# Expert rows loaded one item further ahead, with nine places for output rows and three for h as read

## The chip, the cores and the metric

The kernel runs on one core of one Trainium2 chip. The metric is the device time of one execution in microseconds (us). Three runs of the kernel before took 938.18, 938.24 and 940.92 us; the median is 938.24 us.

## The reference

Three stages are computed in float32. The first is a linear attention with a complex decay over 4 batches, 8 heads, 768 steps and a head size of 48; its output is read as 3072 rows of 384. The second, which is the one that matters here, is a mixture of experts with 8 experts, each row going to the one with the highest logit:

```python
for e in range(E):                      # E = 8
    xe = x[expert_idx == e]             # rows of 384
    h = np.maximum(xe @ w1[e], 0.0)     # 384 -> 1024
    out[expert_idx == e] = gate_w[expert_idx == e, None] * (h @ w2[e])   # 1024 -> 384
```

The third is a small network on all 3072 rows: `((x @ w1) * (x @ w2)) @ w3 @ w_out`, in which the kernel folds `w3 @ w_out` into one matrix beforehand.

## The kernel before, in words

The engines are TensorE (PE), VectorE (DVE), ScalarE (ACT), GpSimd (POOL) and SyncE (SP). Each has its own instruction stream, written out by hand, and they wait for each other by semaphores. The order of the work is thus the order of the calls in each engine's part.

The attention stage takes about the first 345 us. It scatters each row, with its gate and its number, into a DRAM tensor `x_by_expert`, sorted by expert. The expert stage runs from there to about 635 us. It has `NS` = 31 items (`NT` + `E` - 1); an item is a block of 128 rows of one expert, and tables made on the chip (`tab`, `par`, `src_i`, `dst_i`) say which expert and which rows. The last stage follows, dense on PE until the end.

One item i goes through these steps, and the items overlap:

- **Load (SP, `load_rows`, L566 to L574).** Four DMAs bring the 128 x 384 values of x into one of `XR` = 3 buffers `xb`, and a fifth brings gate and number into columns 384 to 387 of one of `FR` = 8 places `f_in`. SP first waits until DVE has turned the item that had the buffer before (`tx_done`), and until the output rows that had the place before are stored (`y_stored`).
- **Turn x (DVE, `turn_x`, L1712)** into PSUM; **high half (ACT, `copy_xt`, L1211)** and **low half (DVE, `lower_xt`, L1726)** go to `f_xt`, because each float32 product is made of three terms of a high and a low part.
- **Up (PE, `up`, L2067):** 9 matmuls per half of h, 18 in all, with the expert's w1.
- **Turn h (DVE, `turn_h`, L1720)** into `hb`; **write h (ACT, `write_h`, L1226)** to a DRAM tensor `h_turned` with `HD` = 3 places; **read h (SP, `read_h`, L581)** in four DMAs into one of `HR` = 4 places `hr`, in another order of rows. Before it, SP waits for the relu that read that place last, and for the write.
- **Relu (ACT, `relu_h`, L1219)** from `hr` into PSUM, **high half (ACT, `copy_ht`, L1233)** and **low half (DVE, `lower_ht`, L1732)** into `f_ht`.
- **Down (PE, `down`, L2081)**, 24 matmuls with the expert's w2, then **scaling by the gate (DVE, `copy_y`, L1704)** into columns 0 to 383 of the item's place in `f_in`, and the **store (ACT, `store_rows`, L1205)** to `y_dense`.

SP's order in the expert stage is: loads 0 to 2, then for each i the load of item i+3 and the read of h of item i. PE does `up(i)`, then `down(i-3)` (`LAG` = 3). DVE's step i, L1754 to L1763, is, without its conditions:

```python
copy_y(i - LAG - 1); lower_ht(i - LAG); turn_h(i); lower_xt(i + 1); turn_x(i + 2)
```

and ACT's step i, L1255 to L1266, likewise:

```python
copy_ht(i - LAG); copy_xt(i + 1); write_h(i); store_rows(i - LAG - 1); relu_h(i - LAG + 1)
```

In steps 18 to 22 ACT also issues the first loads of the last stage's rows (`load_first_x2`, L1246). POOL loads each expert's weights and splits them into high and low parts in a ring of two (L789, L791), and at the end splits the folded matrix into `wfold_half` (L913). `wfold_half` lies over `hb` and `hr`, so POOL waits for all 62 halves of relu before.

Of the kernel before, what the change touches and what calls it, by code (L numbers as in the profile page):

```python
# [5 lines left out]
def bass_attention_moe_mlp(nc, q, k_in, v, a_re, a_im, w_gate, w1, w2, m1, m2, m3, m_out, out):  # L6
# [8 lines left out]
    P = 128  # L15
# [4 lines left out]
    DM = H * D  # L20
# [36 lines left out]
    with ctx:  # L57
# [6 lines left out]
        def take(n):  # L64
            at = top[0]
            top[0] += n
            assert top[0] <= TOTAL, top[0]
            return at
# [5 lines left out]
        def cols(at, n):  # L74
            return arena[:, at:at + n]
# [133 lines left out]

        FR = 8  # L210
        XR = 3
# [13 lines left out]
        f_ht = [tensor_at(f"f_ht_{y}", half_at + 2 * DM + y * F, F, fp32r).rearrange("p (j t) -> p j t", j=FC) for y in range(2)]  # L225
        f_in = cols(take(F + 6 * XW), F + 6 * XW)[:, 0:FR * XW].rearrange("p (r w) -> p r w", r=FR)
        assert FR * XW <= F + 6 * XW
        align()
# [6 lines left out]
        wh_at = take(2 * NJ * DM)  # L235
        HR, HD = 4, 3
        hb = [cols(wh_at + i * F, F) for i in range(2)]
        hr = [cols(wh_at + (2 + i) * F, F) for i in range(HR)]
        assert (2 + HR) * F <= 2 * NJ * DM and F == NQ * 2 * P
        xb = [cols(turn_at, DM), cols(row_sel_at, DM), cols(take(DM), DM)]  # L240
# [272 lines left out]
        def _(sp):  # L513
# [52 lines left out]
            def load_rows(i):  # L566
                sp.wait_ge(tx_done, i - XR + 1)
                if i >= FR:
                    sp.wait_ge(y_stored, 16 * (i - FR + 1))
                row = sp.value_load(src_i[0:1, i:i + 1], min_val=0, max_val=E * CAP - P)  # L570
                for x in range(NQ):
                    sp.dma_start(x_blocks(i, x), xs_d[bass.ds(row, P), x * QW:(x + 1) * QW].rearrange("(g t) w -> t g w", t=QP)  # L572
                                 ).then_inc(xin_ready[i % XR], 16)
                sp.dma_start(f_in[:, i % FR, DM:XW], xs_d[bass.ds(row, P), DM:XW]).then_inc(xin_ready[i % XR], 16)  # L574

# [79 lines left out]
            for i in range(XR):  # L655
                row = sp.value_load(src_i[0:1, i:i + 1], min_val=0, max_val=E * CAP - P)
                for x in range(NQ):
                    sp.dma_start(x_blocks(i, x), xs_d[bass.ds(row, P), x * QW:(x + 1) * QW].rearrange("(g t) w -> t g w", t=QP)
                                 ).then_inc(xin_ready[i], 16)
                sp.dma_start(f_in[:, i, DM:XW], xs_d[bass.ds(row, P), DM:XW]).then_inc(xin_ready[i], 16)  # L660
            for i in range(NS):
                if i + XR < NS:
                    load_rows(i + XR)
                read_h(i)
# [12 lines left out]
        def _(pool):  # L677
# [233 lines left out]
            pool.wait_ge(w_loaded[0], 32 * E + 16)  # L911
            pool.wait_ge(relu_done, 2 * NS)
            split(wfold_half[0], wfold_half[1], wfold_sb, wfold_split, 0)  # L913

# [20 lines left out]
        def _(act):  # L935
# [264 lines left out]
            def store_rows(i):  # L1200
                row = act.value_load(dst_i[0:1, i:i + 1], min_val=0, max_val=(NS - 1) * P)
                act.wait_ge(fy_copied, i + 1)
                if i:
                    act.wait_ge(y_stored, 16 * i)
                act.dma_start(ys_d[bass.ds(row, P), :], f_in[:, i % FR]).then_inc(y_stored, 16)  # L1205

# [102 lines left out]
        def _(dve):  # L1309
# [392 lines left out]
            def copy_y(i):  # L1702
                dve.wait_ge(fy_done, i + 1)
                V.tensor_scalar(f_in[:, i % FR, 0:DM], psum[:, 5, 0:DM], f_in[:, i % FR, GATE_COL:GATE_COL + 1], None,  # L1704
                                ALU.mult).then_inc(fy_copied, 1)
# [450 lines left out]
```

## Time and profile before

| what | value |
|---|---|
| median of three runs | 938.24 us |
| the profiled execution | 936.44 us |
| its span | 934.5 us |
| PE busy | 871.3 us (93% of the span) |
| DVE busy | 485.2 us (52%) |
| ACT busy | 414.9 us (44%) |
| POOL busy | 415.3 us (44%) |
| mean granted TensorE clock | 0.987 of full speed |

The span goes from the first to the last instruction of one profiled execution; the profiled execution's own time has 1.94 us more around it. Busy time of PE counts matmuls with modelled ends. The chain of work that ended last, followed back, runs for 70% of the span over PE, and 5% of it are DMAs. In a line of a timeline, the bracket at the end gives how long the engine was idle before, and what ended that; "issue" means that nothing the profile shows ended it. A line that begins with an engine's name and q (SPq) is the issuing of DMAs by that engine's sequencer.

### The profile page before, as it was taken

To read this page: it belongs to the slowest core of one execution; us is meant where nothing else is said; L and a number is where in the kernel's file an instruction comes from. 1 tells how busy PE (TensorE), PEld (TensorE's weight loads), DVE (VectorE), ACT (ScalarE), POOL (GpSimd) and SP (SyncE) were. 2 spreads that over 40 slices of the span, in tenths; PEclk is the share of its full clock that TensorE was granted. 3 is DMA by queue.
4 is the path that set the end of the run, shared out by engine and by line. 5 is a ranking of instruction groups with operands and counts; after the bars stand their busy time and mean duration, and the time that the engine had idled before them with its cause. 6 is when DMAs were issued, how large, how long until landed. Compare 5 with 4: busy or idle time off the path is not lost.

```text
span 934.5 us, 17993 instructions
## 1 busy us (share of the span) xinstructions
PE 871.3 (93%) x6386; PEld 769.0 (82%) x6386; DVE 485.2 (52%) x805; ACT 414.9 (44%) x633; POOL 415.3 (44%) x265
## 2 busy tenths in 40 slices
PE   1879999989999997999999999979999999999997
PEld 1668988978988765899999798878989888898987
DVE  4978898988967243555554445622314141413230
ACT  5789889979773521223333232322213131313221
POOL 7556456567554356866598586440000101010101
PEclk9989999999999999999999999989999999999999
DMA  9714534634374248998989998632201002000000
GB/s 238 154 27 87 111 78 88 135 89 96 74 221 185 99 157 280 284 292 262 308 261 280 293 285 243 224 114 43 51 18 40 30 6 63 0 34 1 34 1 34
DMA packets 206666, 124.31 MB, mean 133 GB/s; under 512 B 168592, under 2 KB 192544, under 8 KB 206320
## 3 DMA queue, kind: packets, MB, share of 16 engines
q1 hardware_dynamic: 183328, 61.49, 28.0%
q0 software_dynamic: 10096, 36.23, 11.6%
q10 hardware_dynamic: 13152, 25.38, 7.2%
q8 instruction: 58, 0.95, 0.4%
q14 instruction: 32, 0.26, 0.1%
HBM read 88.00 MB, written 35.06 MB: 132 GB/s over the span
## 4 chain that ended last, share of the span: by engine, by line
PE 70%; ACT 7%; DVE 6%; issue 5%; DMA 5%; POOL 4%; SPq 2%; ACTq 0%; DVEq 0%; POOLq 0%
PE psum L2108 21%; PE psum L2081 11%; PE psum L2120 11%; PE psum L2067 9%; PE psum L468 3%; PE psum L1974 3%; PE psum L1906 3%; DMA arena<-x_by_expert 3%; PE psum L1932 2%; DMA h_turned<-arena 2%; PE psum L1924 2%; PE psum L1943 1%; PE psum L1889 1%; DMA y_dense<-arena 1%; SPq L572 1%
## 5 line engine op out<-in xcount | busy, mean ns | idle before, releaser
L2108 PE MATMUL psum<-x2t,ring 128*128 128x512 f32 x864 | 197.4, 389 | 0.7 <-DVE arena L1704 0.7
L2108 PEld LDWEIGHTS psum<-x2t,ring 128*128 128x128 f32 x864 | 162.0, 188 | 34.4 <-DVE arena L1704 1.0
L2081 PE MATMUL psum<-ring,f_ht 128*128 x744 | 138.3, 341 | 8.8 <-DVE f_ht L1732 8.8
L927 POOL DMA_INDIRECT out_dram<-arena x24 | 23.2, 966 | 275.1 <-ACT arena L1297 268.2
L2081 PEld LDWEIGHTS psum<-ring,f_ht 128*128 128x128 f32 x744 | 132.9, 192 | 13.4 <-issue 11.5
L2067 PE MATMUL psum<-ring,f_xt 128*128 x558 | 133.6, 393 | 6.4 <-DVE f_xt L1726 3.1
L1785 DVE TENSOR_TENSOR ab_f<-psum,a_sb 128x512 f32<-128x512 f32 x48 | 33.2, 691 | 193.4 <-ACT a_sb L1287 193.4
L2067 PEld LDWEIGHTS psum<-ring,f_xt 128*128 128x128 f32 x558 | 104.0, 188 | 29.6 <-issue 8.9
L2120 PE MATMUL psum<-wfold_half,ab 128*128 128x384 f32 x576 | 101.0, 334 | 0.0
L2120 PEld LDWEIGHTS psum<-wfold_half,ab 128*128 128x128 f32 x576 | 100.2, 188 | 0.5
L1287 ACT COPY a_sb<-psum 128x512 f32<-128x512 f32 x48 | 28.2, 587 | 154.4 <-PE psum L2108 146.1
L468 PE MATMUL psum<-arena 128*128 128x128 f32 x512 | 70.8, 287 | 27.6 <-DVE arena L1319 19.2
L791 POOL TENSOR_TENSOR ring<-stage,ring 128x3072 fp32r<-128x3072 f32 x14 | 95.5, 6820 | 1.2
L468 PEld LDWEIGHTS psum<-arena 128*128 128x128 f32 x512 | 58.8, 147 | 34.5 <-POOL arena L719 19.2
L1219 ACT ACTIVATE psum<-arena 128x512 f32<-128x512 f32 x62 | 34.8, 594 | 66.8 <-issue 47.0
L1720 DVE STREAM_TRANSPOSE arena<-psum 128x512 f32<-128x512 f32 x62 | 43.7, 710 | 38.6 <-PE psum L2067 36.9
L789 POOL CAST ring<-stage 128x3072 fp32r<-128x3072 f32 x14 | 38.5, 2749 | 48.1 <-PE psum L2067 30.3
L1211 ACT CAST f_xt<-psum 128x384 fp32r<-128x384 f32 x31 | 14.9, 480 | 97.4 <-PE psum L2067 93.6
L1712 DVE STREAM_TRANSPOSE psum<-arena 128x384 f32<-128x384 f32 x31 | 22.2, 716 | 62.6 <-DMA arena<-x_by_expert 61.1
L764 POOL TENSOR_TENSOR arena<-arena 128x512 f32<-128x512 f32 x24 | 31.2, 1301 | 52.0 <-DVE arena L1375 45.2
L1906 PE MATMUL psum<-arena 64*128 64x128 f32 x768 | 50.7, 283 | 1.3 <-POOL arena L765 1.3
L1906 PEld LDWEIGHTS psum<-arena 64*128 64x128 f32 x768 | 46.1, 192 | 3.9 <-POOL arena L765 1.7
(186 smaller groups left out, 1418.1 us busy)
## 6 DMA issues: line engine op xcount, KB each, us to landing
stage<-in_moe_w_dram POOLq DMA_DIRECT2D x28, 768.0 KB, 8.3
h_turned<-arena ACTq DMA_DIRECT2D x31, 512.0 KB, 5.9
arena<-h_turned SPq DMA_DIRECT2D x124, 128.0 KB, 4.0
y_dense<-arena ACTq DMA_DIRECT2D x31, 194.0 KB, 5.1
arena<-x_by_expert SPq DMA_DIRECT2D x124, 48.0 KB, 5.2
arena<-in_a_re_dram SPq DMA_DIRECT2D x24, 192.0 KB, 3.9
arena<-in_a_im_dram SPq DMA_DIRECT2D x24, 192.0 KB, 3.8
arena<-in_q_dram SPq DMA_DIRECT2D x24, 192.0 KB, 3.0
```

The source lines that it names most:

```text
L468: return nc.tensor.transpose(psum[:, bank, c0:c0 + P], src, ident)
L764: nc.gpsimd.tensor_tensor(qt[0][:, i], src, cs[n % 2][:, i], ALU.mult)
L789: nc.gpsimd.tensor_copy(hi, src).then_inc(done, 1)
L791: nc.gpsimd.tensor_tensor(lo, src, hi.bitcast(fp32), ALU.subtract).then_inc(done, 1)
L1219: nc.scalar.activation(psum[:, 3 + half, :].rearrange("p (j s t) -> p j s t", j=4, s=NQ), rows[:, 4 * half:4 * half + 4], ACT.Relu).then_i ...
L1720: V.transpose(hb[i % 2][:, half * BANK:(half + 1) * BANK].rearrange("p (q j t) -> p q j t", q=2, j=FC), psum[:, 1 + half, :].rearrange("p ...
L1785: V.tensor_tensor(ab_f[:, j % 2], psum[:, second_bank(n, j), :], a_sb[:, j % 2], ALU.mult).then_inc(ab_ready, 1)
L1906: last = mm(psum[:, A_BANK + r, g * P:(g + 1) * P], kt[y][r0:r0 + HB, i, g, :], qt[y][r0:r0 + HB, i, g, :], start=(y == 0), stop=(y == 1))
L2067: last = mm(psum[:, 1 + half, :], f_xt[x][:, kc, :], w1_ring[y][:, bass.ds(pr, 1), at:at + BANK].rearrange("p o f -> p (o f)"), start=(kc ...
L2081: last = mm(psum[:, 5, 0:DM], f_ht[x][:, j, :], w2_ring[y][:, bass.ds(pr, 1), j * DM:(j + 1) * DM].rearrange("p o c -> p (o c)"), start=(j ...
L2108: last = mm(psum[:, bank, :], m_half[m][x][:, kc, j * P:(j + 1) * P], x2t[y][:, kc, :], start=(kc == 0 and x + y == 0), stop=(kc == KC - 1 ...
L2120: last = mm(psum[:, 6 + t % 2, 0:DM], ab[x][:, j, t * P:(t + 1) * P], wfold_half[y][:, j, :], start=(j == 0 and x + y == 0), stop=(j == NJ ...
```

## The change

Load 3 is issued ahead of the loop, and in the loop load i+4 stands in the place of load i+3, in front of the read of h of item i. The number of places for output rows goes from 8 to 9, so that load i+4 still waits for the store of item i-5. The ninth place is taken from the places for h as read, which go from 4 to 3: it lies behind them in the same stretch of memory, where `wfold_half` is written later, so POOL waits for 27 stores as well before it splits. `f_in` becomes a list of nine pieces, and its uses are rewritten accordingly.

```diff
--- before.py
+++ after.py
@@ -207,7 +207,7 @@
         stage = [tensor_at(f"stage_{i}", stage_at + i * W, W, fp32) for i in range(2)]
         m_raw = [tensor_at(f"m_raw_{i}", stage_at + i * W, W, fp32) for i in range(2)]
 
-        FR = 8
+        FR = 9
         XR = 3
         QP = 32
         NQ = P // QP
@@ -223,8 +223,8 @@
         half_at = take(2 * (DM + F))
         f_xt = [tensor_at(f"f_xt_{y}", half_at + y * DM, DM, fp32r).rearrange("p (k t) -> p k t", k=KC) for y in range(2)]
         f_ht = [tensor_at(f"f_ht_{y}", half_at + 2 * DM + y * F, F, fp32r).rearrange("p (j t) -> p j t", j=FC) for y in range(2)]
-        f_in = cols(take(F + 6 * XW), F + 6 * XW)[:, 0:FR * XW].rearrange("p (r w) -> p r w", r=FR)
-        assert FR * XW <= F + 6 * XW
+        f_in_at = take(F + 6 * XW)
+        assert 8 * XW <= F + 6 * XW
         align()
         x2_at = take(8 * XW)
         x2 = cols(x2_at, 8 * DM).rearrange("p (b g w) -> p b g w", b=2, w=QW)
@@ -233,10 +233,11 @@
         x2t_at = take(2 * KC * BANK)
         x2t = [tensor_at(f"x2t_{y}", x2t_at + y * KC * BANK, KC * BANK, fp32r).rearrange("p (k t) -> p k t", k=KC) for y in range(2)]
         wh_at = take(2 * NJ * DM)
-        HR, HD = 4, 3
+        HR, HD = 3, 3
         hb = [cols(wh_at + i * F, F) for i in range(2)]
         hr = [cols(wh_at + (2 + i) * F, F) for i in range(HR)]
-        assert (2 + HR) * F <= 2 * NJ * DM and F == NQ * 2 * P
+        f_in = [cols(at, XW) for at in [f_in_at + r * XW for r in range(8)] + [wh_at + (2 + HR) * F]]
+        assert len(f_in) == FR and (2 + HR) * F + XW <= 2 * NJ * DM and F == NQ * 2 * P
         xb = [cols(turn_at, DM), cols(row_sel_at, DM), cols(take(DM), DM)]
         ids_f = cols(take(2 * NT), 2 * NT).rearrange("p (t w) -> p t w", w=2)
         m3_early, m3t_early, mo_early, fo_at = fold_place(fold_at, EARLY)
@@ -571,7 +572,7 @@
                 for x in range(NQ):
                     sp.dma_start(x_blocks(i, x), xs_d[bass.ds(row, P), x * QW:(x + 1) * QW].rearrange("(g t) w -> t g w", t=QP)
                                  ).then_inc(xin_ready[i % XR], 16)
-                sp.dma_start(f_in[:, i % FR, DM:XW], xs_d[bass.ds(row, P), DM:XW]).then_inc(xin_ready[i % XR], 16)
+                sp.dma_start(f_in[i % FR][:, DM:XW], xs_d[bass.ds(row, P), DM:XW]).then_inc(xin_ready[i % XR], 16)
 
             def read_h(i):
                 if i >= HR:
@@ -657,10 +658,11 @@
                 for x in range(NQ):
                     sp.dma_start(x_blocks(i, x), xs_d[bass.ds(row, P), x * QW:(x + 1) * QW].rearrange("(g t) w -> t g w", t=QP)
                                  ).then_inc(xin_ready[i], 16)
-                sp.dma_start(f_in[:, i, DM:XW], xs_d[bass.ds(row, P), DM:XW]).then_inc(xin_ready[i], 16)
+                sp.dma_start(f_in[i][:, DM:XW], xs_d[bass.ds(row, P), DM:XW]).then_inc(xin_ready[i], 16)
+            load_rows(XR)
             for i in range(NS):
-                if i + XR < NS:
-                    load_rows(i + XR)
+                if i + XR + 1 < NS:
+                    load_rows(i + XR + 1)
                 read_h(i)
 
             for n in range(1, NB):
@@ -910,6 +912,7 @@
             nc.gpsimd.dma_start(wfold_sb, wfold_d.rearrange("(i p) c -> p i c", p=P)).then_inc(w_loaded[0], 16)
             pool.wait_ge(w_loaded[0], 32 * E + 16)
             pool.wait_ge(relu_done, 2 * NS)
+            pool.wait_ge(y_stored, 16 * (FR * (NS // FR)))
             split(wfold_half[0], wfold_half[1], wfold_sb, wfold_split, 0)
 
 
@@ -1202,7 +1205,7 @@
                 act.wait_ge(fy_copied, i + 1)
                 if i:
                     act.wait_ge(y_stored, 16 * i)
-                act.dma_start(ys_d[bass.ds(row, P), :], f_in[:, i % FR]).then_inc(y_stored, 16)
+                act.dma_start(ys_d[bass.ds(row, P), :], f_in[i % FR]).then_inc(y_stored, 16)
 
             def copy_xt(i):
                 act.wait_ge(tx_done, i + 1)
@@ -1701,7 +1704,7 @@
 
             def copy_y(i):
                 dve.wait_ge(fy_done, i + 1)
-                V.tensor_scalar(f_in[:, i % FR, 0:DM], psum[:, 5, 0:DM], f_in[:, i % FR, GATE_COL:GATE_COL + 1], None,
+                V.tensor_scalar(f_in[i % FR][:, 0:DM], psum[:, 5, 0:DM], f_in[i % FR][:, GATE_COL:GATE_COL + 1], None,
                                 ALU.mult).then_inc(fy_copied, 1)
 
             def turn_x(i):
```

## Rows read from the trace of the kernel before

**Rows 1.** Waits that ended during the expert stage, 340 to 640 us

```profile
DVE psum L1712 <- DMA arena<-x_by_expert: 61.1, 20, 9.1
...
PE psum L2081 <- DVE f_ht L1732: 8.8, 6, 2.4
```

**Rows 2.** Engine windows: start:end, length, busy of each engine, PEclk, DMA share, GB/s

```profile
389.00:513.50 124.50, 124.50 (x632) 113.34 (x631) 66.32 (x105) 40.08 (x75) 91.04 (x33) 1.00 0.91 278
513.50:533.10 19.60, 17.29 (x86) 14.81 (x85) 9.52 (x17) 6.04 (x12) 8.50 (x5) 1.00 1.04 316
```

**Rows 3.** Timeline of PE, steady part: start us, us, then what (idle before <-releaser)

```profile
505.19 4.28 PE L2067 MATMUL psum<-ring,f_xt 128*128 x18
...
513.49 4.28 PE L2067 MATMUL psum<-ring,f_xt 128*128 x18
518.62 4.42 PE L2081 MATMUL psum<-ring,f_ht 128*128 x24 [0.84 <-DVE f_ht L1732]
522.88 4.28 PE L2067 MATMUL psum<-ring,f_xt 128*128 x18
527.88 4.43 PE L2081 MATMUL psum<-ring,f_ht 128*128 x24 [0.72 <-DVE f_ht L1732]
533.06 4.39 PE L2067 MATMUL psum<-ring,f_xt 128*128 x18 [0.75 <-issue]
537.29 4.35 PE L2081 MATMUL psum<-ring,f_ht 128*128 x24
...
558.09 4.28 PE L2067 MATMUL psum<-ring,f_xt 128*128 x18
563.02 4.43 PE L2081 MATMUL psum<-ring,f_ht 128*128 x24 [0.65 <-DVE f_ht L1732]
567.43 4.35 PE L2067 MATMUL psum<-ring,f_xt 128*128 x18
```

**Rows 4.** Timeline of DVE, the three transposes of x behind which PE waited

```profile
515.87 0.70 DVE L1712 STREAM_TRANSPOSE psum<-arena 128x384 f32<-128x384 f32 x1 [5.20 <-DMA arena<-x_by_expert]
...
525.06 0.71 DVE L1712 STREAM_TRANSPOSE psum<-arena 128x384 f32<-128x384 f32 x1 [5.15 <-DMA arena<-x_by_expert]
...
560.18 0.71 DVE L1712 STREAM_TRANSPOSE psum<-arena 128x384 f32<-128x384 f32 x1 [4.93 <-DMA arena<-x_by_expert]
```

**Rows 5.** Timeline of SP, two successive loads of x (items 20 and 21)

```profile
494.66 2.29 SPq L572 DMA_DIRECT2D arena<-x_by_expert  x4
...
503.70 3.05 SPq L572 DMA_DIRECT2D arena<-x_by_expert  x4
```

**Rows 6.** Timeline of PE, filling of the pipeline

```profile
369.57 4.34 PE L2067 MATMUL psum<-ring,f_xt 128*128 x18 [1.72 <-POOL ring L791]
375.73 4.43 PE L2081 MATMUL psum<-ring,f_ht 128*128 x24 [1.82 <-DVE f_ht L1732]
380.52 4.36 PE L2067 MATMUL psum<-ring,f_xt 128*128 x18 [0.36 <-issue]
384.72 4.35 PE L2081 MATMUL psum<-ring,f_ht 128*128 x24
```

**Rows 7.** Timeline of DVE, filling, transpose of x of item 4

```profile
373.59 0.70 DVE L1712 STREAM_TRANSPOSE psum<-arena 128x384 f32<-128x384 f32 x1 [4.54 <-DMA arena<-x_by_expert]
```

**Rows 8.** Timeline of ACT, filling: copy of item 0, relu of item 1

```profile
370.10 1.06 ACT L1233 CAST f_ht<-psum 128x512 fp32r<-128x512 f32 x2
...
380.55 1.12 ACT L1219 ACTIVATE psum<-arena 128x512 f32<-128x512 f32 x2 [5.75 <-DMA arena<-h_turned]
```

**Rows 9.** Timeline of SP, filling: end of load 3, read of h of item 0

```profile
354.79 0.35 SPq L574 DMA_DIRECT2D arena<-x_by_expert  x1
364.05 1.92 SPq L581 DMA_DIRECT2D arena<-h_turned  x4
```

**Rows 10.** DMA issues between 352 and 364 us: KB each, median us to landing

```profile
arena<-x_by_expert SPq DMA_DIRECT2D x4, 48.0 KB, 10.1
```

**Rows 11.** Timeline of ACT, steady part, relu of item 19

```profile
530.31 0.60 ACT L1219 ACTIVATE psum<-arena 128x512 f32<-128x512 f32 x1 [2.58 <-DMA arena<-h_turned]
```

## The prediction

> **What bounds the kernel now.** The slices of the page show TensorE (PE) busy over the whole span, so first comes the question in which stage it waits, and for what. The change touches the expert stage alone, so the second view is the list of waits of that stage, and two of its lines belong together [rows 1]. VectorE (DVE) waited 20 times and 61.1 us in all, in front of the transpose of x (L1712), for a load of x to land. PE waited for DVE's low half of h (L1732) 6 times, 8.8 us in all. So most of the 61.1 us is idle time of an engine with room, and only what passes through to PE counts. The reader should see how little that is before pricing anything.
>
> The windows say where it passes through [rows 2]. From 389 to 513.5 us PE is busy for all 124.5 us: nothing can be gained there, however late x is. From 513.5 to 533.1 us it is busy 17.29 of 19.60 us, and the DMA share goes from 0.91 to 1.04 (above 1, so overlapped packets are counted; I read it as full). This is where the reads of the next stage's rows (L1246) join in.
>
> The timeline of PE gives the size [rows 3]. An undisturbed item takes 513.49 - 505.19 = 8.30 us (one L2067 and one L2081 block). Three items are longer: 522.88 - 513.49 = 9.39, 533.06 - 522.88 = 10.18 and 567.43 - 558.09 = 9.34 us, so 1.09 + 1.88 + 1.04 = 4.01 us are lost. Each has a wait for L1732 in it (0.84, 0.72, 0.65 us). The 0.75 us before the L2067 block at 533.06 has no releaser and comes right behind a stall; I count it with the stall, which is a choice.
>
> DVE's timeline says why [rows 4]. Its program puts the transpose of item i+2 in front of the low half of an earlier h, so a late x holds that h up too. The three transposes behind which PE waited were themselves idle for 5.20, 5.15 and 4.93 us. Subtracting what reached PE leaves 4.36, 4.43 and 4.28 us: about 4.3 us of lateness is free, and only the rest is paid. That is why the other late loads cost nothing.
>
> **The change, part by part.** *The load moved ahead.* Before, SyncE (SP) issues load i+3, then the read of h of item i. After, load 3 goes ahead of the loop and load i+4 stands in that place. All 31 loads, with their five DMAs each, and all reads of h are still issued once, and from the first read on the order on SP's queue is the same (a load, a read, a load, a read) with each load one item on. So no traffic is added in the steady part; load 21 goes out in the place of load 20. Those two were issued at 494.66 and 503.70 us [rows 5]: 9.04 us apart. Load 21 would then land near 515.87 - 9.04 = 506.8 us, where DVE was ready for it at 515.87 - 5.20 = 510.7 us. Load 22 takes the place of 21, whose data were there at 515.87 us, against a need at 525.06 - 5.15 = 519.9 us (519 once PE no longer stalls). Load 26 gains about one item too, 8.30 us against 4.93 us of waiting. All three waits vanish, with 4.3 us of free lateness behind them. Term: -4.0 us. Bounds: 0, if something else is late in the same places, and -4.0, as no more is lost there.
>
> *The filling.* The L2067 block of item 3 starts at 369.57, that of item 4 at 380.52 us [rows 6]: 10.95 us, 2.65 more than an item. PE waited 1.82 us for L1732, because DVE sat in front of item 4's transpose until 373.59 us [rows 7], although ACT had finished its copy of h by 370.10 + 1.06 = 371.16 us [rows 8]. Load 4 is issued behind the first read of h, which waits until 364.05 us, while SP was done with load 3 at 354.79 + 0.35 = 355.14 us [rows 9]. After the change load 4 follows at once, some 9 us earlier, since DVE has by then turned item 1. Then the low half of h takes what now lies between the end of that transpose and the L2081 block, 375.73 - 374.29 = 1.44 us, and is ready at 372.6 us; L2081 starts when L2067 ends, at 373.91 instead of 375.73 us.
>
> What is late next is h of item 1: ACT's relu at 380.55 us waited 5.75 us for the read of h [rows 8], and that read stays where it was, behind one load. From that relu to L2081 there are 1.12 + 1.06 + 1.44 = 3.6 us if nothing overlaps, so 384.15 us; with halves overlapping (each about 0.55 us), 383.6 us. Before, it started at 384.72 us [rows 6]. Term: -0.6 to -1.1, taken as -0.8 us, and from there on PE is full in either version. Bounds: -2.65 us, the whole loss, if the read lands earlier too; the other end is a loss, below, because the first read of h now has a load in front of it. In the same minutes the four blocks of x issued between 352 and 364 us took 10.1 us to land [rows 10], so this end is far.
>
> *The rings and waits.* Nine places for output rows: load i+4 waits for the store of item i-5, as load i+3 did with eight. Three places for h: the read of item i now waits for the relu of item i-3 (it was i-4), which ACT executes before it writes h of item i, and the read waits for that write anyway. The wait for the transpose of item i+1 likewise lies before the turning of h of item i in DVE's program. GpSimd's new wait, for 27 stores before the last weights are split (L913), comes after its wait for all relus, and ACT issues the last relu only after the 28th store has landed. So all four are covered by program order; nothing queued behind them is held. The ninth place only moves addresses. Terms: 0. The end of the stage (draining, next stage's rows) has no loads of x ahead in it: 0.
>
> **Sum.** -4.0 - 0.8 = -4.8 us. The profiled execution took 936.44 us, a span of 934.5 us and 1.94 us around it; it would become 931.6 us with a span of 929.7. It is 1.80 us below the median of the three runs shown, 938.24 us. Carried over to that median: **933.4 us**.
>
> **Rivals.** *The wait changes its name (no change).* The DMA share of 1.04 is a queue, and moving one kind of load ahead in it does not make it faster: h could be late where x was. For it: ACT's relu of item 19 at 530.31 us is released by a read of h [rows 11]. Adding 3.6 us it allows L2081 of that item at 533.9 us; it ran at 537.29, and in my forecast it would run about 3 us earlier, at 534.3 us [rows 3]. Only 0.4 us of room is left, so h need be only a little later. Against it: h has its own room of 3 us now, and the read's place in the queue is unchanged. If all of the steady part came back as waits for h, only the filling would be left: 938.24 - 0.8 = 937.4 us.
>
> The Trainium skill, "DMA: Bandwidth & Descriptors", section "Issuing engines are not separate DMA queues", says that DMAs started by any engine share the same 16 DMA engines and interleave; by that rule the waits would pass from x to h as in this rival, and the share of 1.04 agrees with it as far as this trace goes.
>
> *The read of h behind the load (slower).* Place: the first reads of h, behind load 4 on SP's queue. Load 4 goes out right behind a load that took 10.1 us [rows 10]. If it lands at about 368.4 and the read, only then served, takes 10.1 us itself, h of item 0 is there at 378.5 us, and L2081 starts at 378.5 + 3.6 = 382.1 instead of 375.73 us: +6.4 us. It decides from the point where that read lands after 375.73 - 3.6 = 372.1 us; now it lands by 370.10 - 1.12 = 369.0 us. With the reads pushed back in the same way in the full stretch, the -4.0 us are lost too: 938.24 + 6.4 = 944.6 us. Against it: the read is issued some 9 us after the end of load 3, and in the steady part no load is added in front of any read.
>
> The Trainium skill, same page, section "Queues, rings and completion order", says that on each DMA engine the descriptors of one row are consumed in ring order; by it the read would come behind all of load 4, at the 944.6 us of this rival at worst, and at the forecast if load 4 is through by then. No row here shows the order inside a ring.
>
> **Numbers.** A difference within 0.3%, 2.8 us here, cannot be told from no change. The forecast has 0.68 and ends in "faster" (933.4, from 931.6 to 935.4); the rival with h late has 0.20, partial forms included, the slower rival 0.07. The remaining 0.05 is for larger gains: the median run is 1.80 us longer than the profiled one, and if that were more waits of this kind the gain would be up to 4.01 + 2.65 + 1.80 = 8.5 us. Low end: 938.24 - 8.0 = 930.2 us. High end: 938.0 us, which takes in the first rival at 937.4 and a little of noise. Faster by over 0.3%: 0.68 + 0.05, less 0.02 for a forecast that stops short of 2.8 us, so 0.71; same: 0.20 + 0.02 = 0.22; slower: 0.07.
>
> **What would show it.** Right: DVE's waits before L1712 fall from 61.1 us to under 15 us, the L2067 blocks between 500 and 570 us follow each other at 8.30 us, the L2081 block of the filling starts within 0.3 us of the end of the L2067 block before it, and the span is near 929.7 us. Wrong: PE's waits for L1732 stay near 8.8 us in all with ACT waiting longer for reads of h in front of L1219 (first rival), or the first relu comes after 372 us (second). A shorter wait for x with an unchanged span would refute the step from DVE to PE.

## The result and the profile after

Twelve runs beside twelve of the kernel before gave medians of 930.46 us (927.27 to 933.23) and 937.26 us (929.07 to 943.08). The ratio is 0.9941, with a 95% interval of 0.9917 to 0.9965: faster by 0.59%, about 5.5 us. The two medians by themselves lie 6.8 us apart (0.73%), which the interval holds too. The prediction was 933.4 us, from 930.2 to 938.0, and a gain of 4.8 us. The 938.24 us to which it was carried over is the median of the first three of these twelve runs, 0.98 us above that of all twelve. The profiled execution took 932.95 us with a span of 930.9 us.

The list of waits of the expert stage comes first (in the changed kernel the lines of the matmuls, the transposes and the relu are 3 higher: L1715 is the transpose of x, L1735 the low half of h, L1222 the relu, L2070 the up and L2084 the down product):

```profile
ACT psum L1222 <- DMA arena<-h_turned: 17.1, 7, 4.4
...
DVE psum L1715 <- DMA arena<-x_by_expert: 16.0, 3, 9.3
...
PE psum L2084 <- DVE f_ht L1735: 4.8, 2, 2.4
```

VectorE waited 61.1 us in 20 transposes before [rows 1] and waits 16.0 us in 3 now. PE's 8.8 us behind the low half of h became 4.8 us, and those two waits lie in the draining of the stage, after 600 us. The same two made up 4.8 of the 8.8 us before, so the other four, 4.0 us, are all gone. What has grown is ACT's waiting for reads of h: 17.1 us, against this line before:

```profile
ACT psum L1219 <- DMA arena<-h_turned: 11.5, 3, 5.7
```

The timeline of PE in the stretch that lost 4.01 us before [rows 3], and that of VectorE with the transposes there [rows 4]:

```profile
507.40 4.28 PE L2070 MATMUL psum<-ring,f_xt 128*128 x18
...
515.71 4.28 PE L2070 MATMUL psum<-ring,f_xt 128*128 x18
...
524.01 4.28 PE L2070 MATMUL psum<-ring,f_xt 128*128 x18
...
532.32 4.28 PE L2070 MATMUL psum<-ring,f_xt 128*128 x18
```

```profile
513.01 0.72 DVE L1715 STREAM_TRANSPOSE psum<-arena 128x384 f32<-128x384 f32 x1
...
521.32 0.71 DVE L1715 STREAM_TRANSPOSE psum<-arena 128x384 f32<-128x384 f32 x1
524.21 0.62 DVE L1707 TENSOR_SCALAR arena<-psum,arena 128x384 f32<-128x384 f32 x1 [2.18 <-PE psum L2084]
```

The up blocks follow each other at 8.30 and 8.31 us, and the transposes start without idle time in front of them; VectorE now waits 2.18 us for PE, where it waited 5 us for x.

The filling, PE and then SP [rows 6, 9]:

```profile
364.45 4.37 PE L2070 MATMUL psum<-ring,f_xt 128*128 x18 [1.55 <-POOL ring L791]
371.38 5.95 PE L2070 MATMUL psum<-ring,f_xt 128*128 x18 [2.56 <-POOL ring L793]
377.17 4.35 PE L2084 MATMUL psum<-ring,f_ht 128*128 x24
381.35 4.28 PE L2070 MATMUL psum<-ring,f_xt 128*128 x18
385.47 4.35 PE L2084 MATMUL psum<-ring,f_ht 128*128 x24
```

```profile
357.13 2.33 SPq L573 DMA_DIRECT2D arena<-x_by_expert  x4
359.64 0.43 SPq L575 DMA_DIRECT2D arena<-x_by_expert  x1
365.42 1.77 SPq L582 DMA_DIRECT2D arena<-h_turned  x4
```

Load 4 is issued at 357.13 us, ahead of the first read of h. The first down block (377.17 us) starts as the up block before it ends, without the 1.82 us of before. But that up block came 2.56 us late, because POOL's split of the second expert's weights was not done, and then took 5.95 instead of 4.34 us. The change is visible and its gain is not: the time from the first up block to the fifth is 381.35 - 352.41 = 28.94 us, against 380.52 - 351.41 = 29.11 us. How this is to be read is taken up below.

One loss that the kernel before did not have in this place stands further on. ACT waits 4.36 us for a read of h, its copy follows late, and the up block behind the down block comes 9.65 us after the one before, 1.35 us more than an item. That the late copy is the cause is read from the order of events; the 0.89 us of idle time in front of that up block have no releaser in the profile:

```profile
407.18 1.12 ACT L1222 ACTIVATE psum<-arena 128x512 f32<-128x512 f32 x2 [4.36 <-DMA arena<-h_turned]
408.24 1.06 ACT L1236 CAST f_ht<-psum 128x512 fp32r<-128x512 f32 x2
```

```profile
406.27 4.28 PE L2070 MATMUL psum<-ring,f_xt 128*128 x18
410.58 4.45 PE L2084 MATMUL psum<-ring,f_ht 128*128 x24
415.92 4.39 PE L2070 MATMUL psum<-ring,f_xt 128*128 x18 [0.89 <-issue]
```

### The profile page after: what moved, and what is told of

The parts are those of the page before. It is cut to its first block, busy times and chain, and to the rows that moved or that the text cites. A ratio compares the mean times of both kernels' runs of the same rounds, so it can differ in the third digit from the quotient of the medians.

```text
span 930.9 us, 17993 instructions
## 1 busy us (share of the span) xinstructions
PE 871.6 (94%) x6386; PEld 770.2 (83%) x6386; DVE 487.1 (52%) x805; ACT 415.2 (45%) x633; POOL 416.0 (45%) x265
## 4 chain that ended last, share of the span: by engine, by line
PE 73%; DVE 7%; ACT 6%; POOL 5%; issue 5%; DMA 2%; SPq 1%; ACTq 0%; DVEq 0%; POOLq 0%
PE psum L2111 21%; PE psum L2084 14%; PE psum L2070 13%; PE psum L2123 11%; PE psum L1909 3%; PE psum L469 3%; PE psum L1935 2%; PE psum L1946 1%; PE psum L1927 1%; PE psum L1892 1%; PE psum L1977 1%; POOL arena L767 1%; DVE arena L1322 1%; DMA stage<-in_moe_w_dram 1%; POOL arena L755 1%
## 5 line engine op out<-in xcount | busy, mean ns | idle before, releaser
L2070 PE MATMUL psum<-ring,f_xt 128*128 x558 | 135.1, 396 | 6.9 <-POOL ring L793 2.6
L2084 PE MATMUL psum<-ring,f_ht 128*128 x744 | 136.6, 338 | 4.8 <-DVE f_ht L1735 4.8
L2084 PEld LDWEIGHTS psum<-ring,f_ht 128*128 128x128 f32 x744 | 131.7, 190 | 8.3 <-issue 6.2
L2070 PEld LDWEIGHTS psum<-ring,f_xt 128*128 128x128 f32 x558 | 105.2, 190 | 30.0 <-issue 8.8
L1222 ACT ACTIVATE psum<-arena 128x512 f32<-128x512 f32 x62 | 34.8, 593 | 64.6 <-issue 41.8
L791 POOL CAST ring<-stage 128x3072 fp32r<-128x3072 f32 x14 | 38.5, 2750 | 46.3 <-PE psum L2070 28.9
L1707 DVE TENSOR_SCALAR arena<-psum,arena 128x384 f32<-128x384 f32 x31 | 19.1, 615 | 75.6 <-PE psum L2084 75.6
```

The lines of the kernel that those rows point to most:

```text
L791: nc.gpsimd.tensor_copy(hi, src).then_inc(done, 1)
L1222: nc.scalar.activation(psum[:, 3 + half, :].rearrange("p (j s t) -> p j s t", j=4, s=NQ), rows[:, 4 * half:4 * half + 4], ACT.Relu).then_i ...
L2070: last = mm(psum[:, 1 + half, :], f_xt[x][:, kc, :], w1_ring[y][:, bass.ds(pr, 1), at:at + BANK].rearrange("p o f -> p (o f)"), start=(kc ...
L2084: last = mm(psum[:, 5, 0:DM], f_ht[x][:, j, :], w2_ring[y][:, bass.ds(pr, 1), j * DM:(j + 1) * DM].rearrange("p o c -> p (o c)"), start=(j ...
```

## The experiments

Each kernel was run in five rounds beside the kernel before on one chip. The first four shared 35 runs of it (median 936.67 us), the next four 28 (937.36 us), the last four 32 (937.06 us). As the runs of one kernel spread over 6 to 14 us, each profile was also measured by two stretches that the trace gives to 0.01 us: **filling**, from the start of the first up block to that of the sixth, and **steady part**, from the sixth to the last (25 items, which take 25 x 8.305 = 207.6 us at the undisturbed spacing). The term of -0.8 us belongs to the first stretch, that of -4.0 us to the second. In the expectations of the last four runs the filling is counted to the fifth up block only (28.9 us in the first profile of the change), and the steady part from there.

**Places alone.** The change with the old order of loads.

```diff
-            load_rows(XR)
             for i in range(NS):
-                if i + XR + 1 < NS:
-                    load_rows(i + XR + 1)
+                if i + XR < NS:
+                    load_rows(i + XR)
                 read_h(i)
```

> Nine places for output rows and three for h as read, but loads in the old order (load i+3 in front of the read of h of item i). Theory (a late x holds VectorE, and PE behind it): places alone do nothing, 0 us against the kernel before (within 2.8 us); VectorE still waits 40 to 80 us in all in front of the transpose of x, PE 6 to 12 us for the low half of h. Rival (the places are what helps): faster by 4 to 7 us. Rival (three places for h are tight): slower by over 2.8 us.

Measured: 935.95 us, ratio 0.9996 (0.9961 to 1.0031). VectorE waited 52.9 us for x, 15 times, and PE 9.0 us for the low half of h. The steady part was 215.53 us. So the places only make room; neither rival shows.

**Filling alone.** Load 4 ahead of the first read of h, the later loads behind the reads as before.

```diff
             load_rows(XR)
-            for i in range(NS):
+            load_rows(XR + 1)
+            read_h(0)
+            for i in range(1, NS):
+                read_h(i)
                 if i + XR + 1 < NS:
                     load_rows(i + XR + 1)
-                read_h(i)
```

> Load 4 goes ahead of the first read of h; from load 5 on each load stands behind the same read of h as before the change. Theory: only the term of the filling, -0.8 us (from 0 to -2.7); after 390 us the waits for x stay, 25 to 50 us, and PE still loses about 4 us between 389 and 600 us. Rival (first read of h held by load 4): the first relu comes over 3 us later than in the kernel before, counted from the first block of the up product, and the time is 1 to 6 us longer.

Measured: 935.54 us, ratio 0.9995 (0.9964 to 1.0026), which a gain of 0.8 us fits as well as none. The profile decides more: filling 37.17 us against 37.50 in the kernel before and 38.83 with places alone; steady part 211.38 us. After 389 us VectorE waited 32.2 us for x, and PE still lost time behind it. The two lines show one such case, the transpose and the down block held by it:

```profile
517.75 0.70 DVE L1717 STREAM_TRANSPOSE psum<-arena 128x384 f32<-128x384 f32 x1 [5.63 <-DMA arena<-x_by_expert]
```

```profile
520.50 4.43 PE L2086 MATMUL psum<-ring,f_ht 128*128 x24 [1.28 <-DVE f_ht L1737]
```

5.63 us of waiting cost 1.28 us: 4.35 us were free, as before. The first relu came 18.99 us after the first up block (17.63 in the kernel before), so the read is held a little, but not by the 3 us of the rival.

**Steady part alone.** The first read of h in front of load 4, all later loads one item further ahead.

```diff
             load_rows(XR)
-            for i in range(NS):
+            read_h(0)
+            load_rows(XR + 1)
+            for i in range(1, NS):
                 if i + XR + 1 < NS:
                     load_rows(i + XR + 1)
                 read_h(i)
```

> The first read of h stays in front of load 4; from load 5 on the loads stand one item further ahead. Theory: only the term of the steady part, -4.0 us (-3 to -5.5, since unprofiled runs of the kernel before are longer than the profiled one); waits for x after 390 us under 8 us, the wait in the filling stays, and the second read of h, now behind two loads, comes late. Rival (waits pass from x to h): no gain, reads of h take the place of x as what ended the waits.

Measured: 933.14 us, ratio 0.9978 (0.9952 to 1.0003). No wait for x is left after 389 us, and up to the last up block no wait of PE behind a low half of h; the steady part is 208.57 us, the filling 37.62 us. As the interval just reached no change, it was run once more beside the change:

> The steady part alone once more, beside the change on one chip. Theory as it stands after the run with the filling alone (that term is 0): as fast as the change, within 1.5 us, -3.5 to -5.5 us against the kernel before. Rival (both parts are needed): 2 us or more slower than the change.

> The change beside the three runs above. Every theory: ratio 0.992 to 0.997 to the kernel before; filling 28.9 us.

Measured: 932.69 us, ratio 0.9957 (0.9937 to 0.9976), beside the change with 932.51 us, ratio 0.9967 (0.9935 to 0.9998). The 28.9 us expected of the change's first five up blocks did not come again: they took 26.38 us. So most of the gain is in the order of the loads of the steady part. What the filling adds cannot be told from such medians.

**VectorE's order.** Loads, places and SP as in the kernel before; on VectorE the transpose of x stands behind the low half of h of the next step.

```diff
             turn_x(0)
             lower_xt(0)
-            turn_x(1)
             for i in range(NS):
...
                 if i >= LAG:
                     lower_ht(i - LAG)
+                if i + 1 < NS:
+                    turn_x(i + 1)
                 turn_h(i)
                 if i + 1 < NS:
                     lower_xt(i + 1)
-                if i + 2 < NS:
-                    turn_x(i + 2)
```

> Loads, places and SP's order as in the kernel before; on VectorE the transpose of x of item i+1 is done in step i behind the low half of h, instead of in step i-1 as its last operation. The loads are as late as ever, but a late x no longer holds a low half of h. Theory (the cost runs through VectorE's program order): PE's waits for the low half of h between 385 and 600 us vanish (from 2.2 us to under 0.5 us), gain 2 to 5 us, though x lands no earlier. Rival (the transfers themselves are what the full DMA stretch limits): no gain, within 2 us of the kernel before.

Measured: 932.31 us, ratio 0.9966 (0.9936 to 0.9996), a gain without any load being earlier. The loads are late as before, and yet only 5.5 us of waiting for x are left after 389 us, because x is asked for later. PE's waits for L1732 were to vanish there, and 2.8 us in two places remain. The larger of them is no longer due to x:

```profile
524.52 0.60 ACT L1219 ACTIVATE psum<-arena 128x512 f32<-128x512 f32 x1 [4.86 <-DMA arena<-h_turned]
```

```profile
518.43 0.72 DVE L1712 STREAM_TRANSPOSE psum<-arena 128x384 f32<-128x384 f32 x1 [3.78 <-DMA arena<-x_by_expert]
...
526.19 1.29 DVE L1732 TENSOR_TENSOR f_ht<-psum,f_ht 128x512 fp32r<-128x512 f32 x2 [4.57 <-ACT f_ht L1233]
```

```profile
527.91 5.99 PE L2080 MATMUL psum<-ring,f_ht 128*128 x24 [2.40 <-DVE f_ht L1732]
```

x was late here by 3.78 us, and the up block behind it came 8.66 us after the one before (521.16 - 512.50 us), 0.35 us more than an item. The same load, that of item 21, was there 2.56 us sooner in the kernel before, at 515.87 us, and still cost PE a wait of 0.84 us [rows 3, 4]. The low half at 526.19 us waited 4.57 us for ACT, and ACT 4.86 us for a read of h. So the cost of x does run through VectorE's program order, and behind x the next late thing is the read of h. But this profile does not show the gain in the steady part, which takes 213.66 us, against 212.67 in the kernel before: the item with the late h alone loses 4.27 us. What is shorter in it is the filling (35.94 us, against 37.50; no down block waits behind x in it, and the clock stayed up behind a wait of 2.67 us) and the draining (by 3.07 us, where the clock stayed up as well; see below). How much of the gain of the runs comes from the hold on VectorE is thus not shown.

**Order alone.** The new order with eight and four places: in the kernel before, only the loop of SP is replaced by that of the change.

```diff
+            load_rows(XR)
             for i in range(NS):
-                if i + XR < NS:
-                    load_rows(i + XR)
+                if i + XR + 1 < NS:
+                    load_rows(i + XR + 1)
                 read_h(i)
```

> The new order of loads with the old eight and four places: load i+4 must wait for the store of item i-4, one item newer, and the read of h of item i stands behind that wait. Theory: waits for x go as with the change (under 25 us in all), but SP waits over 30 us in all for stores of output rows, and reads of h come about 3 us later, which takes up their room of 3 us; the time lies between the two kernels, -1 to -5 us. Rival (ninth place not needed): as fast as with the change, -5.5 us and no wait of PE behind h. Rival (the wait for the store holds h): slower than the kernel before by over 2.8 us.

Measured: 938.57 us, ratio 1.0026 (0.9997 to 1.0054). The waits for x fall to 24.3 us, as expected, and SP waits for stores of output rows for 67.7 us, 18 times. But the gain that was expected does not come, and the loss of over 2.8 us that the second rival asks for is not shown either: the wait stands in front of the reads of h.

```profile
SPq L569 <- DMA y_dense<-arena: 67.7, 18, 9.3
```

```profile
520.42 0.60 ACT L1220 ACTIVATE psum<-arena 128x512 f32<-128x512 f32 x1 [9.24 <-DMA arena<-h_turned]
```

```profile
514.63 4.28 PE L2068 MATMUL psum<-ring,f_xt 128*128 x18
523.75 5.99 PE L2082 MATMUL psum<-ring,f_ht 128*128 x24 [4.83 <-DVE f_ht L1733]
529.58 4.28 PE L2068 MATMUL psum<-ring,f_xt 128*128 x18
```

One late read of h (ACT waits 9.24 us) makes an item of 529.58 - 514.63 = 14.95 us, 6.6 more than an undisturbed one, out of the 8.4 us that the steady part of 216.03 us loses in all. The ninth place is what makes the new order worth anything.

**One item later.** The load of item i+3 behind the read of h of item i, in the kernel before.

```diff
             for i in range(NS):
+                read_h(i)
                 if i + XR < NS:
                     load_rows(i + XR)
-                read_h(i)
```

> Eight and four places; the load of item i+3 goes behind the read of h of item i, one item later than in the kernel before. Theory (x is paid for beyond about 4.3 us of lateness): most loads are now later than that, VectorE waits over 100 us for x, and the time grows by 5 to 25 us. Rival (x is hidden anyway, the gain of the change is something else): within 2.8 us of the kernel before.

Measured: 981.99 us, ratio 1.0491 (1.0444 to 1.0538): 44.6 us, nearly twice the upper end of what was expected. The direction holds, and the size shows what the estimate left out:

```profile
DVE psum L1712 <- DMA arena<-x_by_expert: 135.2, 28, 9.2
...
PE psum L2081 <- DVE f_ht L1732: 31.4, 10, 4.7
```

```profile
445.77 4.28 PE L2067 MATMUL psum<-ring,f_xt 128*128 x18
454.65 6.43 PE L2081 MATMUL psum<-ring,f_ht 128*128 x24 [4.60 <-DVE f_ht L1732]
460.92 4.28 PE L2067 MATMUL psum<-ring,f_xt 128*128 x18
```

The idle time is 4.60 us, and the block behind it takes 6.43 instead of 4.35 us. PE paid for this wait twice. Six blocks after 389 us took 5.93 to 6.43 us, which is about 10 us of the 44.6.

**The change with VectorE's order.** The same edit on VectorE as above, on the changed kernel.

> The change, and besides the transpose of x of item i+1 in step i behind the low half of h on VectorE. Theory: with x early there is no hold left to remove, so it is as the change alone, -5.5 us against the kernel before, within 2 us. Rival (VectorE's order still costs): 2 us or more faster than the change. A transpose put in front of the turning of h could also delay h by 0.7 us an item, which costs nothing as long as the reads of h have room.

> The change itself once more, beside the runs above on one chip. Every theory: -5.5 us against the kernel before (ratio 0.992 to 0.997); in the profile waits for x after 390 us under 8 us, and a rest of one or two waits of PE behind a late h.

Measured: 931.03 us, ratio 0.9920 (0.9895 to 0.9946), beside the change with 931.14 us, ratio 0.9949 (0.9919 to 0.9979). The medians do not differ. In its one profile the steady part is 207.90 us, 0.3 us above 25 undisturbed items. It is as good as the change, and not shown to be better.

**Weights earlier.** The changed kernel with POOL's first loads of weights behind x of item 0.

```diff
-            pool.wait_ge(xin_ready[1], 16 * (NQ + 1))
+            pool.wait_ge(xin_ready[0], 16 * (NQ + 1))
```

> The change, and besides GpSimd issues the loads of the second expert's weights when x of item 0 has landed, not x of item 1. Theory (the filling is set by the first split of weights, which is why loading x earlier there brought nothing): from the first up block to the fifth 28.9 us become 26.5 to 27.5 us, the idle time before the block of item 3 falls from about 2.6 to 1.6 us and that block runs at full clock (4.35 instead of 5.9 us); 1 to 2.5 us faster than the change. Rival (the weights now delay x of items 1 and 2 and the writes of h by as much): filling not shorter, time within 1 us of the change or longer.

Measured: 931.91 us, ratio 0.9952 (0.9921 to 0.9983), against 932.51 us of the change beside it: no difference. The profile looked like a success, with 26.51 us from the first up block to the fifth. But the change itself, profiled in the same series, shows 26.38 us. POOL's timeline says why the edit did little:

```profile
346.79 3.12 POOL L871 DMA_DIRECT2D stage<-in_moe_w_dram  x4 [2.94 <-DMA arena<-x_by_expert]
359.67 2.75 POOL L791 CAST ring<-stage 128x3072 fp32r<-128x3072 f32 x1 [9.76 <-DMA wfold_rows<-arena]
```

The loads are issued at 346.79 us, counted from the first up block 3 to 5 us earlier than in the three profiles of the change, and the split still starts at 359.67 us, since it waits for the store of the last folded rows. It starts 8.03 us after the first up block; in the change's third profile, where it waits for the same store, it is 8.27 us. In the first two profiles of the change it waited for the weights themselves. The filling of this one profile, 35.59 us to the sixth block, is the shortest of all with the change in it, but the medians do not show it. With VectorE's order as well:

> The change with both additions: weights issued behind x of item 0, and the transpose of x on VectorE behind the low half of h. Theory: what each brought alone is added, at most 3 us faster than the change, steady part at 216 us. Rival (nothing left to gain): as the change.

Measured: 930.73 us, ratio 0.9944 (0.9913 to 0.9974), in its profile with a steady part of 207.92 us. Here the rival of the weights showed: x of item 1 came late, PE waited 3.20 us before the second up block, and the first five took 29.66 us. No version beats the change by more than these runs can tell.

## Why the prediction was right, and where it was not

The starts of the first, sixth and last up block before and after:

```profile
351.41 4.58 PE L2067 MATMUL psum<-ring,f_xt 128*128 x18
388.91 4.28 PE L2067 MATMUL psum<-ring,f_xt 128*128 x18
601.58 4.35 PE L2067 MATMUL psum<-ring,f_xt 128*128 x18 [0.48 <-issue]
```

```profile
352.41 4.56 PE L2070 MATMUL psum<-ring,f_xt 128*128 x18
389.66 4.28 PE L2070 MATMUL psum<-ring,f_xt 128*128 x18
599.55 4.36 PE L2070 MATMUL psum<-ring,f_xt 128*128 x18 [0.38 <-issue]
```

The two stretches, by kernel and by the order of loads in them:

| kernel | starts, us | filling | steady part |
|---|---|---|---|
| before | 351.41, 388.91, 601.58 | 37.50 old | 212.67 old |
| places alone | 350.03, 388.86, 604.39 | 38.83 old | 215.53 old |
| filling alone | 351.50, 388.67, 600.05 | 37.17 new | 211.38 old |
| steady part alone | 351.19, 388.81, 597.38 | 37.62 old | 208.57 new |
| the same again | 350.14, 388.62, 596.60 | 38.48 old | 207.98 new |
| the change | 352.41, 389.66, 599.55 | 37.25 new | 209.89 new |
| the change again | 350.45, 387.74, 597.51 | 37.29 new | 209.77 new |
| the change, third | 352.01, 389.12, 597.18 | 37.11 new | 208.06 new |

**The steady term** was -4.0 us. The means are 213.19 us in the old and 208.85 us in the new order, -4.3 us, and the two groups do not overlap. Of the kernels left out of the table, the three with further edits on the change have 207.90, 207.93 and 207.92 us, VectorE's order on the old loads 213.66, and the new order without the ninth place 216.03. The step from VectorE to PE holds: the free lateness of 4.3 us came out as 4.35 us with the filling alone, and with places alone as 4.36, 4.37 and 4.35 us (x waited for 4.98, 6.88 and 5.51 us, PE 0.62, 2.51 and 1.16). The bound of -4.0 us, "as no more is lost there", was too tight: the three profiles with the old order in this part lose 5.0, 7.9 and 3.8 us against 25 undisturbed items (of the 5.0 us of the kernel before, 0.86 lie in its last item, which is about as long in the change). The two profiles compared above give only -2.8 us, since the change lost 1.35 us of it again behind a late h. The spread of the runs does not help: 14 us before against 6 after in the first comparison, but 12 against 12 in the last.

**The filling term** was -0.8 us. Against the 37.50 us of the kernel before, the three profiles of the change are 0.21 to 0.39 us shorter; against the 38.83 us of places alone, which also has the old order, 1.5 to 1.7 us. The means of the table, 38.11 and 37.21 us, differ by 0.9 us without overlap, but that this comes near 0.8 us is in part luck, as the causes in the old group differ (below). The sign is borne out in these profiles, the size is not shown, and the path was only half foreseen. In the third profile of the change it went as predicted: the down block starts at once, and then h of item 1 is late.

```profile
374.20 4.35 PE L2084 MATMUL psum<-ring,f_ht 128*128 x24
378.39 4.28 PE L2070 MATMUL psum<-ring,f_xt 128*128 x18
384.85 4.43 PE L2084 MATMUL psum<-ring,f_ht 128*128 x24 [2.18 <-DVE f_ht L1735]
```

The 2.18 us are that wait: ACT's relu there waited 6.59 us for the read of h. Counted from the first up block, the fifth comes 2.73 us sooner than in the kernel before and the sixth 0.39 us. In the other two profiles of the change the split of the weights was late first, and the wait for x before it would have been hidden under that: in the profile of the kernel with the steady part alone the old order costs nothing up to the fifth block either (28.82 us). What it loses then comes one block later: from the fifth to the sixth it takes 9.78, 8.80 and 9.76 us in the three profiles with a late split, the new order 8.31 us. Only the first of these, places alone, lost it behind x. In the two profiles of the steady part alone, h of item 1 was late, read behind two loads, which is a mixed order that neither the kernel before nor the change has:

```profile
381.21 1.12 ACT L1224 ACTIVATE psum<-arena 128x512 f32<-128x512 f32 x2 [4.64 <-DMA arena<-h_turned]
```

That cover was in the rows [rows 6], as 1.72 us of waiting for POOL, and the working of the filling did not ask what would happen if it grew. The sum, -4.3 us and -0.2 to -0.9 us by the profiles, agrees with the runs: -0.59%, -0.51% and -0.33% in three comparisons, whose intervals all hold the forecast of -0.51%.

**The terms at nothing** held but for one. Places alone changed nothing, and the last weights are still split behind the last relu, 0.13 us after its end at 619.17 us, as before (0.14 us, at 621.29 us), though the list of waits names a store there. That the wait for the store was covered by program order is nearly true with nine places (SP waited 6.0 us for it in 3 loads, against 0.4 us before) and not with eight (67.7 us).

The draining was put at nothing, and between the two profiles it is 1.55 us shorter. These are its two down blocks behind a wait, before and after:

```profile
612.51 6.00 PE L2081 MATMUL psum<-ring,f_ht 128*128 x24 [2.40 <-DVE f_ht L1732]
620.88 5.87 PE L2081 MATMUL psum<-ring,f_ht 128*128 x24 [2.37 <-DVE f_ht L1732]
```

```profile
610.50 5.90 PE L2084 MATMUL psum<-ring,f_ht 128*128 x24 [2.40 <-DVE f_ht L1735]
618.77 4.43 PE L2084 MATMUL psum<-ring,f_ht 128*128 x24 [2.37 <-DVE f_ht L1735]
```

The waits are the same; what differs is PE's clock behind the second. In the six other profiles of the table none of these two blocks was slow (places alone, filling alone, the change's third) or one (the steady part alone twice, the change again), so it does not go with the order of the loads. The span fell by 3.6 us: the first up block came 1.0 us later, the filling took 0.25 us less, the steady part 2.8 and the draining 1.55. In these two profiles the two terms thus brought 3.0 us, not 4.8, and the draining's 1.55 us are luck.

**The rival "the wait changes its name"** is right in a small part. ACT's waits for reads of h grew, and the item at 415.92 us above lost 1.35 us behind one. It did not come in the full stretch, where it was put: the relu of item 19 came at 531.73 us and its down block at 536.44 us, which leaves 1.1 us of room by the prediction's 3.6 us. The Trainium skill, "DMA: Bandwidth & Descriptors", section "Issuing engines are not separate DMA queues", lets all transfers share the same engines; that the waits pass from x to h once x is out of the way, in the run with VectorE's order and in the change, agrees with it.

**The slower rival** was right in its mechanism and wrong in its price. The first relu comes 19.36, 20.05 and 17.58 us after the first up block in the profiles of the change, against 17.54 to 18.48 us in the four with the old filling. The Trainium skill, same page, section "Queues, rings and completion order", has descriptors of one row consumed in ring order; a read behind a load that comes up to 2.4 us later than in the kernel before agrees with it, though no run here isolates a ring. These 2.4 us lay beside the wait for the weights and cost nothing that the profiles show.

**The signs named beforehand**: waits before L1715 were to fall under 15 us and are 16.0 us, all three at the start of the stage; the spacing of 8.30 us and the down block at the end of the up block came as named. The span is 930.9 instead of 929.7 us: its first up block started at 352.41 instead of 351.41 us, and the 1.8 us by which the two terms fell short in this profile were nearly made up by the draining.

Two things stay open. The size of the filling's gain rests on one profile per kernel, three for the change, and no comparison of runs is fine enough for it. And when the split of the weights starts, from 8.0 to 9.4 us after the first up block in the profiles of the change and its variants, was not brought under control.

## What to carry to other kernels

A long sum of waits on an engine with room is not a cost: follow it to the engine that bounds the stage, subtract what is free on the way (here 4.3 us per item), and price the rest. When a transfer is late through a queue that waits on other things, one place further ahead in that queue can be worth a whole item's time (9.04 us here [rows 5]), but only if the buffers that it needs come free one place earlier too; the same order without the ninth place gained nothing that the runs show. And before pricing a wait that goes, look for the wait that lies beside it, since it may cover the gain.

## What the runs showed of the hardware

A wait of PE can cost more than its length. In the run with the order alone, the granted clock was 1.00 before and during a wait of 4.85 us and fell as work came back (columns as in [rows 2], the engines being PE, its weight loads, DVE, ACT and POOL):

```profile
518.90:523.75 4.85, 0.02 (x2) 0.01 (x1) 1.67 (x3) 2.49 (x5) 0.00 (x0) 1.00 1.06 310
523.75:527.70 3.95, 3.95 (x14) 3.95 (x15) 2.00 (x4) 0.00 (x0) 0.00 (x0) 0.57 1.17 260
527.70:529.58 1.88, 1.88 (x13) 1.88 (x11) 0.00 (x0) 0.63 (x2) 0.00 (x0) 1.00 1.04 343
```

0.57 is a mix that is mostly the lower level, 1.2 GHz, for 3.95 us, and then 2.4 GHz again: the block took 5.99 instead of 4.35 us. In the filling of the change the clock was 0.50 from 371.38 to 374.60 us, behind a wait of 2.56 us. It can fall before the work is back: in the run with the load one item later it was 0.50 from 452.21 to 454.65 us, in the second half of a wait of 4.60 us, and 0.66 over the block behind. And it does not fall every time: behind 2.67 us, in the run with VectorE's order, it stayed at 1.00 and the block took 4.36 us.

Counted over all fourteen profiles, from the first up block to the last down block: behind the 38 waits of 1.05 to 2.18 us no block was slow. Behind the 40 waits of 2.33 to 2.72 us the block took 5.87 to 6.04 us in 19 cases and 4.36 to 4.45 us in 21. Behind the ten of 3.12 us and more it always took 5.93 us or more. So a wait of about 2.4 us costs 2.4 us or 4 us, and nothing in these rows says beforehand which; two profiles of one kernel differ by 1.5 us for it, a third of this change's gain.

The Trainium skill, "TensorE: Matmul & The Clock Gate", lists in its Part 1 two states, a clock of 1.2 GHz when idle and 2.4 GHz when busy; the two levels in these rows agree. The prediction had no term for a fall of the clock, and none was needed for the waits that went, 0.65 to 1.82 us long.
